# The next head's mid score tile moves ahead of a head's first value product

**Profile.** How to read it: one execution, slowest core, us unless ns; L and a number is a source line. 1 busy time by engine, 2 the same in 40 slices (tenths; PEclk the granted TensorE clock), 3 DMA queues, 4 the chain that set the end, 5 groups by cost and what they waited for, 6 DMA issues and landing times.

```text
span 586.2 us, 12798 instructions
## 1 busy us (share of the span) xinstructions
PE 567.6 (97%) x3623; PEld 342.7 (58%) x3624; DVE 322.5 (55%) x991; ACT 271.6 (46%) x448; POOL 185.7 (32%) x165
## 2 busy tenths in 40 slices
PE   8999999999999999999999999999999999999994
PEld 7868787878787878693333333333783333333333
DVE  5867777777777767474246846756773220322111
ACT  4757656765676567301444444331101444444410
POOL 3777729090909200011110311222321222222223
PEclk9999999999999999999999999999999999999998
DMA  8979645444540171019999679644568798831111
GB/s 187 315 172 266 161 99 130 113 106 95 130 111 1 40 263 65 19 44 379 417 340 399 241 295 382 233 175 156 211 204 317 265 309 323 330 111 43 47 54 63
DMA packets 37261, 111.59 MB, mean 190 GB/s; under 512 B 6036, under 2 KB 10644, under 8 KB 36160
## 3 DMA queue, kind: packets, MB, share of 16 engines
q1 hardware_dynamic: 33152, 99.01, 52.6%
q0 software_dynamic: 4080, 12.22, 5.9%
HBM read 102.66 MB, written 12.06 MB: 196 GB/s over the span
## 4 chain that ended last, share of the span: by engine, by line
PE 85%; DMA 4%; issue 3%; POOL 3%; DVE 2%; SPq 1%; ACT 1%; POOLq 0%; DVEq 0%; ACTq 0%
PE psum L976 42%; PE psum L773 12%; PE psum L806 12%; PE psum L745 10%; PE psum L963 4%; DMA qraw<-in_q_dram 2%; PE psum L760 2%; PE psum L822 2%; DMA xraw<-moe_in,rows_in 1%; PE psum L882 1%; POOL KT L363 1%; PE psum L978 1%; POOL qraw L361 0%; POOL QT L369 0%; ACT hid L1202 0%
## 5 line engine op out<-in xcount | busy, mean ns | idle before, releaser
L976 PE MATMUL psum<-w1ring,XT 128*64 x304 | 134.5, 595 | 0.7 <-ACT XT L1195 0.5
L976 PE MATMUL psum<-w2ring,HT 128*64 x336 | 133.7, 552 | 1.3 <-ACT HT L1210 0.6
L978 PE MATMUL psum<-wright,XT 128*64 128x512 f32 x304 | 134.5, 595 | 0.0
L978 PE MATMUL psum<-wright,HT 128*64 128x512 f32 (+1 forms) x336 | 133.7, 552 | 0.0
L1259 DVE TENSOR_SCALAR_CACHE_REDUCE probs<-psum 128x384 f32<-128x384 f32 x204 | 102.3, 551 | 4.8 <-PE psum L760 3.7
L1095 ACT ACTIVATE probs<-probs,nmax 128x1152 f32<-128x1152 f32 x72 | 90.7, 1261 | 8.2 <-DVE nmax L1262 6.9
L976 PEld LDWEIGHTS psum<-w2ring,HT 128*64 128x64 f32 x336 | 45.9, 137 | 83.1 <-issue 79.1
L745 PE MATMUL psum<-KT,QT 128*128 128x384 f32 x396 | 85.7, 352 | 1.7 <-DVE KT L1406 0.7
L976 PEld LDWEIGHTS psum<-w1ring,XT 128*64 128x64 f32 x304 | 40.1, 137 | 79.7 <-issue 79.7
L773 PE MATMUL psum<-ident,probs 128*128 128x128 f32 x648 | 82.5, 274 | 0.2 <-DVE PT L1267 0.2
L773 PEld LDWEIGHTS psum<-ident,probs 128*128 128x128 f32 x648 | 73.4, 140 | 10.0 <-issue 7.7
(11 more groups left out here) (163 smaller groups left out, 579.3 us busy)
## 6 DMA issues: line engine op xcount, KB each, us to landing
w1ring<-in_moe_w_dram SPq DMA_DIRECT2D x64, 512.0 KB, 7.1
w2ring<-in_moe_w_dram SPq DMA_DIRECT2D x64, 512.0 KB, 7.1
qraw<-in_q_dram SPq DMA_DIRECT2D x30, 288.0 KB, 9.9
kraw<-in_k_dram SPq DMA_DIRECT2D x14, 576.0 KB, 9.1
V<-in_v_dram SPq DMA_DIRECT2D x8, 576.0 KB, 3.9
moe_in<-zero SPq DMA_DIRECT2D x9, 256.0 KB, 3.1
wnext<-in_next_w_dram SPq DMA_DIRECT2D x1, 2304.0 KB, 17.4
out_dram<-moe_in SPq DMA_DIRECT2D x1, 2304.0 KB, 9.3
```

Source lines behind the costliest of these rows:

```text
L976: pe.matmul(psum[0:GRAIN, b, 0:width], lhs[:, c * P:c * P + GRAIN], left, start=first, stop=last, skip_group_check=True)
L978: return pe.matmul(psum[GRAIN:P, b, 0:width], lhs[:, c * P + GRAIN:(c + 1) * P], wright[k][:, cols], start=first, stop=last, skip_group_ch ...
```

**Starting point.**

- median of 3 runs: 587.33 us (587.14 to 588.93)
- profiled execution, its own time: 588.16 us
- its span in the profile: 586.2 us
- PE (TensorE matmul) busy: 567.6 us (97%)
- DVE (VectorE) busy: 322.5 us (55%)
- ACT (ScalarE) busy: 271.6 us (46%)
- POOL (GpSimd) busy: 185.7 us (32%)
- L745 scores of full tiles, x396: 85.7 us busy
- L773 transposes, x648: 82.5 us busy
- L806 value products, x576: 73.4 us busy
- L1259 scaling, copy and maximum of a third, x204: 102.3 us busy, 4.8 idle before
- L1267 VectorE's copies of transposes, x64: 41.3 us busy, 8.4 idle before
- L1095 exponentials, x72: 90.7 us busy, 8.2 idle before

**Task.**

```python
def _attn_ref(q, k, v):                    # 2 x 8 x 1152 x 64
    q_pool = q.reshape(B, H, S // 2, 2, D).mean(axis=3)        # 576 query rows a batch
    scores = scale * np.matmul(q_pool, k.transpose(0, 1, 3, 2))
    scores = scores - np.max(scores, axis=-1, keepdims=True)
    attn = np.exp(scores)
    attn = attn / (np.sum(attn, axis=-1, keepdims=True) + 1e-09)
    return np.matmul(attn, v)
# then x = _moe_ref(x): each token through its best of 8 experts, up to a capacity
# then _moe2_ref(x): the same for tokens with a positive skip score, the rest passed on
```

**Patch.** In every head but head 0, the next head's MID scores, its maximum and its exponential go ahead of the first value product on all three engines, and the scores wait for the second step of GpSimd's cut instead of its end. In odd heads, the last among them, the transposes of batch 0 are split 2, 2, 2, 3 around the scores instead of 3, 3, 3, and VectorE takes the maximum of MID+4 ahead of its copy of tile 8. VectorE's order of tile 2, MID+2, tile 5, MID+3 stays as it was.

```diff
@@ scores (TensorE)
+                elif t == MID:
+                    mid_scores(h, par)
+                    return
                 else:
                     pe.wait_ge(kq_cut, h)
-                if t == MID and not (isinstance(h, int) and h == 0):
-                    mid_scores(h, par)
-                    return
@@ mid_scores
                 before = thirds_before(h, MID)
+                pe.wait_ge(kq_step, h * 4 - 2)
@@ head (TensorE), odd heads
-                        turn_tiles(0, h, 0, 3)
+                        turn_tiles(0, h, 0, 2)
                         scores(h, par, MID + 2)
-                        turn_tiles(0, h, 3, 6)
+                        turn_tiles(0, h, 2, 4)
                         scores(h, par, MID + 3)
+                        turn_tiles(0, h, 4, 6)
+                        scores(h, par, MID + 4)
                         turn_tiles(0, h, 6, 9)
-                        scores(h, par, MID + 4)
+                    if not last:
+                        scores(h + 1, 1 - par, MID)
 
                 attend(0, h, par)
-                if not last:
+                if isinstance(h, int) and h == 0:
                     scores(h + 1, 1 - par, MID)
@@ head (ScalarE)
                 exponentiate(h, MID + 4)
+                if not last and not (isinstance(h, int) and h == 0):
+                    exponentiate(h + 1, MID)
                 copy_output(0, h, par)
 
                 copy_tiles(1, h, 0, 1)
                 safe_sums(1, h)
-                if not last:
+                if isinstance(h, int) and h == 0:
                     exponentiate(h + 1, MID)
@@ head (VectorE), odd heads
                         copy_tiles(0, h, 5)
                         invert(0, h, par)
                         maximum(h, MID + 3)
+                        maximum(h, MID + 4)
                         copy_tiles(0, h, 8)
-                        maximum(h, MID + 4)
+                    if not last:
+                        maximum(h + 1, MID)
                 copy_output(0, h, par)
 
-                if not last:
+                if isinstance(h, int) and h == 0:
                     maximum(h + 1, MID)
```

**Forecast.** TensorE was taken to bound the attention stage. Four odd heads at 2.65 us net add 10.6 us and three even heads gain 0.4 in all: 587.3 + 10.6 - 0.4 = 597.5 us, range 593.5 to 600.5.

**Outcome.** The kernel now needs 2.0% more time.

| | before | after |
|---|---|---|
| median | 588.29 us (587.14 to 591.15, 6 runs) | 600.83 us (599.51 to 601.09, 6 runs) |
| span of the profiled execution | 586.2 us | 599.0 us |
| PE busy | 567.6 us (97%) | 571.4 us (95%) |
| DVE busy | 322.5 us | 322.6 us |
| start of the last transposes back to rows, the end of attention | 248.96 us | 259.72 us |

The ratio of after to before is 1.0199 (95% interval 1.0177 to 1.0221): 12.5 us slower. Attention ends 10.8 us later, which is most of it; 2.0 us more are lost behind it in the profiled execution.

What follows compares the result with a forecast made beforehand.

Steps and rivals of the forecast that it cites:

- both waits: Odd heads: TensorE waits 1.0 + 0.2 us for score banks at MID+3 and 1.4 + 0.2 us at MID+4.
- VectorE's own wait for tile 2: Odd heads: VectorE idles 1.2 us until tile 2 is transposed, before copying it and reading MID+2.
- The gain at the value product: Mid tile's matmuls ahead of the value product fill waits there, winning back 0.1 to 0.2 us a head.
- The rival of 584.5 us: Value products hide larger waits, score banks free in time: some 0.4 us over seven heads; faster by over 0.3%: 0.04.
- The direction: Whole kernel: slower by over 0.3%, chance 0.93; within 0.3%, 0.03.

**Why the prediction was right, and where its terms were off.**

**The main cause.** The kernel got slower because in odd heads TensorE and VectorE wait for each other: TensorE now transposes only two tiles ahead of each score tile, while VectorE still copies transposed tile 2 before it reads score tile MID+2, and tile 5 before MID+3. The copy waits for a transpose that TensorE makes one score tile later, and the score banks stay full meanwhile. With that interleave alone added to the kernel before, the time was 601.98 us (ratio 1.0228, 1.0211 to 1.0245); with the whole change but VectorE reading each score tile ahead of its copy, it was 586.86 us (ratio 0.9973). The changed kernel took 600.83 us.

**The mechanism, forecast stall by stall.** The prediction walked one odd head on the clock of the kernel before and named both waits. It put 1.0 + 0.2 us before and within MID+3 and 1.4 + 0.2 before and within MID+4, 2.8 in sum. The trace of head 5 has 1.07 + 0.27 and 1.57 + 0.28, 3.19 in sum. VectorE's own wait for tile 2 was not too small in the forecast: it put 1.2 us, and 1.10 was measured. One piece that it left out is the inversion of the sums (`invert`), which VectorE runs between its copy of tile 5 and its reading of MID+3: that reading starts 0.70 us behind the copy (179.22 to 179.92), against 0.61 for MID+2 behind tile 2 (175.51 to 176.12). The other 0.3 us are not traced to a single step of it. The Trainium skill says in "PSUM — Partial Sum Buffer", Engine vs sequencer instructions, that VectorE's queue is strictly first in, first out. The trace agrees: VectorE stood idle 1.10 us before a copy while the scores for the instruction behind it lay ready.

**The gain at the value product was missed.** The prediction let 0.1 to 0.2 us a head come back when the mid tile moves ahead of the value product, in odd and even heads. None came. Head 2, an even one, took 17.45 us before (77.81 to 95.26) and 17.44 after (79.09 to 96.53). In odd heads the start of the mid tile lies 1.40 us behind that of the last three transposes, which take 1.23 elsewhere. A wait of the mid tile for score banks is an unlikely reason: the last odd head has no mid tile there, and its value product starts 1.40 us behind the three transposes too (243.42 to 244.82). So an odd head lost 3.11 to 3.16 us net (15.30 to 18.41 in head 1), not 2.65, and four of them about 12.6 us, not 10.6.

**A gain that the prediction didn't count.** The mid scores no longer wait for the end of GpSimd's cut. In head 0, TensorE waited 1.44 us for it; that wait is gone. With this wait alone moved earlier the kernel took 586.89 us, ratio 0.9984 (0.9975 to 0.9994). From the start of head 0's value product to the transposes behind it took 7.47 us before (29.38 to 36.85) and 5.95 after (29.05 to 35.00), and head 0's value product itself started 0.3 us sooner. That 0.3 us is no effect of the change that can be told: over the traces of all six kernels this start lies between 29.05 and 29.86 us. The terms then add up for attention: +12.6 - 1.5 - 0.3 = +10.8, measured +10.8 (248.96 to 259.72).

**What lies behind attention.** The expert layers took 2.0 us more in the profiled execution (339.3 against 337.2). In the first of them TensorE once waited for a token gather that had landed before it was wanted in the kernel before. TensorE's timeline of the changed kernel there; the step from one of these rows to the next is 15.35 us where nothing waits.

```profile
329.01 0.66 PE L967 MATMUL psum<-ident,xraw 128*128 128x128 f32 x4
...
345.93 0.65 PE L967 MATMUL psum<-ident,xraw 128*128 128x128 f32 x4 [1.51 <-DMA xraw<-moe_in,idx_x]
...
362.09 0.66 PE L967 MATMUL psum<-ident,xraw 128*128 128x128 f32 x4
```

The two steps are 16.92 and 16.16 us, 2.4 us too long in sum. A wait for a gather of 0.9 to 1.1 us stands in the same layer also with the old interleave put back, with the new interleave alone and with VectorE's order turned, but not in the kernel before nor with the semaphore step alone. It doesn't follow the length of attention, since the kernel with VectorE's order turned has an attention 1.5 us shorter than before. Each kernel has one traced execution, and the four with the late gather are the slowest execution of their kernel, so it is not shown that the wait belongs to the kernel and not to the execution. Why the gather comes late is open; no run was spent on it. In the traced executions these 2.0 us are most of what attention leaves of the difference between forecast and measurement; they are no part of the main cause.

**The sum.** 597.5 us was forecast, 600.83 measured, 0.3 us above the range's upper end of 600.5. The forecast counted from 587.33 us, the median of three runs of the kernel before; with three more it is 588.29. The measured ratio of 1.0199 on 587.33 us gives 599.0. As a loss, 10.2 us was forecast and 12.5 measured. The direction and the mechanism held. The size was short by three terms: 0.4 us an odd head in the stalls, 0.1 to 0.2 us a head of a gain that didn't come, and the expert layers' 2 us; against them stood the 1.5 us in head 0 that weren't counted. The rival of 584.5 us, that full busy time hides waits at the value products, fell: the kernel with VectorE's order turned keeps the early mid tile and ends attention at 247.41 us, against 247.85 with the semaphore step alone, and 0.30 us of these 0.44 lie between them already where head 1's mid transposes start (48.21 and 48.51).

**What to carry to other kernels.**

When the order of work changes on one engine, walk the order of every engine that shares its buffers, row by row: here a copy that stood harmlessly ahead of a read became a stall of 1.1 to 1.6 us on TensorE each time its input moved behind one more score tile. With in-order engines and one set of banks, a consumer should first free what its producer wants next, and only then wait for what the producer makes after that. TensorE, busy for all of a 31 us stretch, had no slack for such a cycle, and moving its own work about gave nothing back: only the earlier semaphore step paid, 1.3 us by the medians and 0.9 by the ratio.

**What the runs showed that was not expected.**

The idle time that the page of the profile assigns understates such a wait. It gives 8.7 us ended by VectorE's reads over four odd heads, where start-to-start distances give about 12.6. Two things hide the rest. Score tiles whose banks come free one by one are listed as longer (1.58 us instead of 1.30) and count as busy. And a group of transposes is listed to end 0.24 us behind the start of what follows where nothing waits (172.95 + 1.03 against 173.74), so that much of a wait behind it counts as busy too. PE busy rose from 567.6 to 571.4 us with the same matmuls. With its reads ahead of its copies, VectorE lagged behind TensorE by 0.33 us a step for three steps without any wait at the three score banks. And a gather in the expert layers, far behind the change, landed late in four of six traced executions, at 0.9 to 1.5 us each time.
